# Attention and two mixture layers: queries and keys loaded in transfers of 64 rows

## The edit

Each load of a `qk` tile is issued as two transfers, partitions 0 to 63 and 64 to 127, with the rows of DRAM that belong to them. Both count on the tile's semaphore, and who waits for the tile waits for both.

```diff
             def load_scores(b, i):
                 row = (QUADS * b + i) * JT * P
                 for j in range(JT):
-                    sp.dma_start(qk[i][:, j, :], qk_t[row + P * j:row + P * (j + 1)]).then_inc(qk_loaded[i][j], 16)
+                    for first in range(0, P, DH):
+                        rows = slice(first, first + DH)
+                        at = row + P * j + first
+                        sp.dma_start(qk[i][rows, j, :], qk_t[at:at + DH]).then_inc(qk_loaded[i][j], 16)
...
                 if j is not None:
-                    pe.wait_ge(qk_loaded[i][j], 16 * (b + 1))
+                    pe.wait_ge(qk_loaded[i][j], 32 * (b + 1))
...
-            act.wait_ge(qk_loaded[0][0], 16)
+            act.wait_ge(qk_loaded[0][0], 32)
             for n in range(2):
                 load_chunk(n)
```

## The program it belongs to

```python
# batch 4, 8 heads, 512 local + 32 global positions, head size 64
k_all, v_all = concat(k_g, k_l), concat(v_g, v_l)
out_g = sm(scale * q_g @ k_all.T) @ v_all
s_l   = concat(scale * q_l @ k_g.T, where(abs(i - j) <= 32, scale * q_l @ k_l.T, -1e9))
x     = concat(out_g, sm(s_l) @ v_all)          # [4, 544, 512]
# first layer: x_prev is x shifted by one position
xk, xr = mu_k * x + (1 - mu_k) * x_prev, mu_r * x + (1 - mu_r) * x_prev
x = sigmoid(xr @ w_r) * (relu(xk @ w_k) ** 2 @ w_v)
# second layer: expert e(s) of token s, with its gate p
out[b, s] = p[e] * (relu(x[b, s] @ w1[e]) @ w2[e])
```

## The kernel as it stood

| | |
|---|---|
| time, median of 3 runs | 627.32 us (627.22 to 628.27) |
| the profiled execution's own time, and its span | 628.33 us, 626.3 us |
| TensorE busy over the span | 607.7 us (97%) |
| granted TensorE clock, mean | 0.995 |
| chain that ended last | TensorE 82%, VectorE 8%, issue 3% |
| loads of `qk` | 32 transfers, 448 KB each; issue to landing 3.1 us least, 6.2 median, 11.3 most |
| moved, 0 to 5 us, 5 to 10, 10 to 16, 16 to 24, 24 to 31 | 200, 333, 369, 361, 385 GB/s |
| moved, 31 to 47 us, 47 to 62 | 271, 258 GB/s |
| the same stretches, TensorE busy | 3.35 of 5 us, 3.34 of 5, 5.50 of 6, 8.00 of 8, 6.59 of 7, 14.45 of 16, 15.00 of 15 |

### Profiler output for the unedited kernel

How to read it: one execution, slowest core, us unless ns; L and a number is a source line. 1 busy time by engine, 2 the same in 40 slices (tenths; PEclk the granted TensorE clock), 3 DMA queues, 4 the chain that set the end, 5 groups by cost and what they waited for, 6 DMA issues and landing times.

```text
span 626.3 us, 14701 instructions
## 1 busy us (share of the span) xinstructions
PE 607.7 (97%) x4483; PEld 504.6 (81%) x4484; DVE 410.8 (66%) x1164; ACT 321.3 (51%) x698; POOL 176.2 (28%) x241
## 2 busy tenths in 40 slices
PE   7999999999999999999999999999999999999994
PEld 6778888888788888889979877788788888888883
DVE  3767779745779697786979959948626336372621
ACT  5767779667515714631544853647516226351610
POOL 4545545600000000000000231675723412552240
PEclk9999999999999999999999999999999999999998
DMA  8987786002210010000004751787825414672000
GB/s 302 374 269 249 265 278 220 18 2 85 74 62 0 1 50 18 0 33 35 0 32 155 247 223 57 282 304 258 326 82 174 167 39 131 214 245 93 12 29 3
DMA packets 32935, 84.66 MB, mean 135 GB/s; under 512 B 4602, under 2 KB 7418, under 8 KB 32896
## 3 DMA queue, kind: packets, MB, share of 16 engines
q1 hardware_dynamic: 26816, 70.03, 32.0%
q0 software_dynamic: 3200, 8.92, 4.2%
q10 hardware_dynamic: 2880, 5.24, 2.6%
HBM read 76.04 MB, written 9.70 MB: 137 GB/s over the span
## 4 chain that ended last, share of the span: by engine, by line
PE 82%; DVE 8%; issue 3%; ACT 2%; POOL 2%; DMA 1%; POOLq 0%; DVEq 0%; ACTq 0%
PE banks L884 21%; PE banks L886 20%; PE banks L885 20%; PE banks L755 3%; PE banks L1074 3%; PE banks L822 2%; DVE we_lo L1526 2%; PE banks L831 2%; PE banks L785 2%; PE banks L769 1%; PE banks L993 1%; PE banks L799 1%; PE banks L795 1%; DMA xg<-x_rows,rows_in 1%; PE banks L846 1%
## 5 line engine op out<-in xcount | busy, mean ns | idle before, releaser
L1493 DVE CUSTOM_DVE_ANT_0 product<-x,xT 128x512 f32<-128x512 f32 x120 | 77.9, 688 | 0.5 <-DMA xT<-in_w 0.3
L1790 ACT ACTIVATE prob<-neg,negmax 128x160 f32<-128x160 f32 (+1 forms) x136 | 59.1, 436 | 30.3 <-DVE negmax L1204 20.6
L1768 DVE TENSOR_SCALAR hid<-banks 128x512 f32<-128x512 f32 x34 | 23.5, 691 | 72.4 <-PE banks L886 71.2
L1900 ACT ACTIVATE k_sum<-banks 128x512 f32<-128x512 f32 (+2 forms) x40 | 21.3, 534 | 90.9 <-PE banks L886 86.3
L884 PE MATMUL banks<-we_hi,hid_hi 128*128 (+1 forms) x160 | 66.4, 415 | 0.2 <-DVE hid_lo L1601 0.2
L884 PE MATMUL banks<-we_hi,xg_hi 128*128 (+1 forms) x160 | 64.6, 404 | 0.6 <-issue 0.6
L686 POOL MEMSET xg<- 128x1024 f32 x1 | 1.0, 952 | 220.9 <-ACT k_raw L1893 220.9
L886 PE MATMUL banks<-we_hi,xg_lo 128*128 (+1 forms) x160 | 62.6, 391 | 0.0
L885 PE MATMUL banks<-we_lo,hid_hi 128*128 (+1 forms) x160 | 62.6, 391 | 0.0
L886 PE MATMUL banks<-we_hi,hid_lo 128*128 (+1 forms) x160 | 62.6, 391 | 0.0
L885 PE MATMUL banks<-we_lo,xg_hi 128*128 (+1 forms) x160 | 62.4, 390 | 0.0
(11 more groups left out here) (295 smaller groups left out, 1486.0 us busy)
## 6 DMA issues: line engine op xcount, KB each, us to landing
xT<-in_w_e SPq DMA_DIRECT2D x36, 512.0 KB, 4.3
raw_end<-in_w_e SPq DMA_DIRECT2D x36, 512.0 KB, 5.0
qk<-in_qk_t SPq DMA_DIRECT2D x32, 448.0 KB, 6.2
vw<-in_v_t SPq DMA_DIRECT2D x32, 256.0 KB, 5.1
w_raw<-in_w_mix ACTq DMA_DIRECT2D x20, 256.0 KB, 4.2
x_rows<-x SPq DMA_DIRECT2D x17, 256.0 KB, 2.0
xT<-in_w SPq DMA_DIRECT2D x8, 256.0 KB, 3.3
vz<-in_v_z SPq DMA_DIRECT2D x8, 128.0 KB, 3.5
```

The source lines that it names most:

```text
L1493: dve.tensor_tensor_reduce(product[:, k % 2, :], x2[:, t, :], w9(e), 1.0, 0.0, ALU.mult, ALU.add, dot[:, t % 2, e:e + 1]).then_inc(dotted, 1)
L1768: dve.tensor_scalar(hid[:, D * h:D * (h + 1)], ps_h[:, h, :], 0.0, None, ALU.max).then_inc(hid_ready, 1)
L1790: act.activation(prob[:, t % 2, c], neg[:, c], ACT.Exp, scale=-1.0, bias=negmax[:, t % 2, k:k + 1], accum_out=rsum[:, t % 2, k:k + 1]).the ...
L1900: act.activation(k_sum[:, f % 2, 0:w], ps_k[:, f % 2, 0:w], ACT.Relu).then_inc(k_copied, 1)
```

## A guess before measuring

TensorE was taken to bound attention, the first 122 us, with transfers staying ahead and added issues hidden after the start. 627.3 + 0.2 us for the start gave 627.5 us, with 626.7 to 629.0 us in 8 of 10 cases.

## On the chip

Change in run time: +2.2%.

With the change the kernel takes 640.34 us (median, 639.9 to 642.69) against 627.32 us before: a ratio of 1.0217, with a 95% interval of 1.020 to 1.0234. It is 13 us slower, far beyond the forecast range.

What follows compares the result with a forecast made beforehand.

Steps and rivals of the forecast that it cites:

- the rate: Loads of queries and keys: bytes, rows and 3,584 B row length unchanged; first tile's 448 KB at 300 to 370 GB/s.
- The start: First scores, waiting for the first tile alone: its second half queues behind the first, costing 0.1 to 0.4 us.
- In the steady state this is hidden.: After the start: 14 us of added issues fit SyncE's waits of 25.7 us for score and 23.3 us for value buffers.
- The way to be slower: 64-row loads at half rate: first tile 1.3 us later, crowded first 30 us lose 1 to 2 us more, 630 us.
- A chance of 20%: Whole kernel: the chance given to its being slower by over 0.2%.

## Review

### Why the prediction was wrong

**The main cause.** Transfers that write only the lower or only the upper 64 partitions move at two thirds of the rate of transfers that reach both halves. A row of 3,584 B took 246 ns instead of 163 ns, 62.9 instead of 41.8 us of the 16 engines for all loads of queries and keys, and while the engines were full they moved 238 instead of 361 GB/s. Attention takes the first 122 us of the kernel before, and the whole loss lies in it. The runs isolate it: with the same number of transfers of the same 224 KB, but all 128 partitions and half of the columns in each, the kernel took 627.83 us against 627.48 us (363 GB/s); with two transfers of 64 whole rows, on even and on odd partitions, 629.04 us (368 GB/s); with lower and upper halves 640.34 us. So some 11 of the 13 us go with the halves and 1.6 us with 64-row transfers as such, each of which takes 0.63 instead of 0.45 us to issue. The Trainium skill's page "SBUF — State Buffer", in the section "Door 1: The DMA port swizzle", says that partitions 0 to 63 reach only 8 of the 16 ports by which transfers enter the memory, and in "Can I just issue two DMAs to hit both halves?" that a second transfer for the other half doesn't mend it. The page gives 196 against 328 GB/s at 1 MiB, a ratio of 0.60. The trace agrees: here a row took 163 and 246 ns, a ratio of 0.66. The second section's sentence that only one transfer over all 128 partitions reaches all 16 ports isn't borne out: two transfers of 64 rows each, even and odd partitions, moved 368 GB/s while the engines were full.

**The step that failed: the rate.** The prediction said that bytes, rows and the row length stay as they are, and moved them at 300 to 370 GB/s as before. Bytes and rows stayed, but the rate did not: the sum took it from a kernel in which each of these transfers spans all partitions. What it added, 0.2 us, was for the second half of the first tile alone.

**The start, put at 0.1 to 0.4 us.** The prediction held that before the change the first scores wait for the first tile alone, and that its second half would land a little behind the first. TensorE had no wait for this tile before: it landed at 3.98 us, and the warm-up matmuls lasted until 4.90 us. With the change it was complete at 5.39 us, so 1.4 us later, of which this slack hid 0.9; with even and odd partitions it was complete at 4.47 us. The first scores started 0.7 us later, the second unit's waited once more, until 7.60 us, and TensorE waited 1.2 us for values behind them. The lower clock lasted longer with it: 16 score matmuls took 1.34 us, where the first 32 had taken 1.76 us, 0.88 us for 16. With only the first batch split the kernel took 631.12 us against 627.48 us, so the start is worth 3.6 us and not 0.2.

**"In the steady state this is hidden."** It is not. With only the later three of the four batches split the kernel took 634.56 us, 7.1 us over the kernel before, and with only the last two 628.56 us, 1.6 us. SyncE's waits for buffers, 25.7 and 23.3 us, were read as room. They are room for issues; the room that counted was that of the DMA engines, busy for 0.75 of the first 122 us before and 0.98 after. Others share these engines: the values (`vw`), whose loads weren't touched, landed 8.3 us after issue instead of 5.1 us, and the weights in 7.0 instead of 4.2 us. TensorE waited for no load of `qk` after 7.60 us. What came late to it was its own program: it stood still for 1.46, 1.48 and 3.24 us in the first pass of its loop over batches, where no wait is recorded, each time until 1.4 to 1.6 us after the end of a packet of 16 KB on the queue that carries instructions, and ran slower after two of the three stops.

**The way to be slower was named, and undersized.** The prediction had a rate that falls by half, with 1.3 us for the first tile and 1 to 2 us for the crowded 30 us, for 630 us in all. The mechanism was right and even the fall was overstated (by a third, not by half). What was missing is that it goes on until the engines' reserve is gone. These loads took 41.8 us of the 16 engines before; at half the rate they would have taken as much again, 0.34 of the 122 us by this estimate, and with 0.75 before that is more than the engines have. Missing too is that stops of TensorE are paid again at a low clock: of the 13.3 us that attention lost in the profiled execution, 6.3 were added idle time and some 7 were slower running. A chance of 20% for it was too low for a doubt that no row of the trace spoke against.

**Why the second batch is dear and the last two are cheap.** They cost 5.5 us (7.1 less 1.6, if the parts add) and 1.6 us, at rows that are slow in all three (228 to 263 ns from one stretch to another). The queue that carries instructions had packets until 77.3 us with the change and none after it until 140.8 us, so only the first two batches had code to wait for. Writing TensorE's loop out, with the change in, brought 8 more of these packets and two stops in the last two batches (0.72 and 2.03 us), and these batches took 60.7 instead of 56.2 us in the profiled execution. This ties the stops to code on its way.

**What stays open.** The kernel with the loop written out took 639.75 us in the median, no more than with the loop, so the price of such stops over many executions isn't known. It is argued and not shown by a run of its own that code on its way is the whole of the second batch's 5.5 us. VectorE's, ScalarE's and GpSimd's loops were left as they were in that run.

### What to carry to other kernels

Keep each load across all partitions and, if it has to be cut, cut its columns: here that was free, and cutting it between partitions 63 and 64 cost 2.2%. Before a change to transfers is called hidden, read the busy share of the DMA engines over the whole stage, beside the issuing queue's waits. Here it was 0.75, the slower rows added 21.1 us of 122 by their own time, 0.17, and the share measured was 0.98. Count a program that is still being brought in among the users of these engines. And a stage that is bound by TensorE can lose more than its waits: here 6.3 us of idle time came with some 7 us at a lower clock.

### What the runs showed of the hardware

- The slow rows are a matter of which partitions one transfer covers. Lower and upper half in turn, on one queue, never made up for each other: 246 ns a row, against 170 ns for even and odd partitions.
- Issuing a transfer of 64 rows took longer than one of 128 rows. Eight of them took 5.04 us with halves and 5.05 us with even and odd partitions, 0.63 us each; a transfer of 128 rows took 0.45 us, and eight of 128 half rows took 3.71 us, 0.46 us each.
- TensorE stops inside groups of matmuls where no wait stands, when its code is still on its way. In the second batch, the first pass of its loop, the stops were 0.63 and 0.74 us before, in a stretch with the DMA engines busy for 0.84, and 1.46, 1.48 and 3.24 us after, at 1.06; none came in the later passes. Each ended 1.4 to 1.6 us after the end of a packet of 16 KB on the queue that carries instructions.
- Full engines slow the rows of others a little: rows of 2,048 B, in loads that weren't changed, took 107 ns with the change and 97 ns before, in the first 122 us.
